# Attention with host-laid-out operands: the transposed probabilities become the stationary operand of the second product

## The edit

The host now lays out the operands: q and k arrive transposed, two heads on the two row halves (`q_pairs`, `k_pairs`, the keys already in the two blocks that a tile needs), the values in the same two blocks with a column of ones behind each head's 64 columns (`v_pairs`), the two scalars as one array of 128 rows, and `w_spatial` transposed. This removes `prep`, `kA`, the zero fills, the turn of the output and the 36 transposes of `w_spatial`. Scores are two products per unit with 64 rows and 256 moving columns. In the second product the transposed probabilities are stationary (128 columns) and the values with their ones move (65 columns); the ones give the row sums, so the exponential writes no sum. The transposes of a unit fill one bank of 512 columns and are copied by one instruction (VectorE every third unit, ScalarE the others). Reciprocal, scaling and split are done for three units at once. All pairs of batch 0 come before those of batch 1, the loops are unrolled, GpSimd makes the flag and the bias tables of heads 2 to 7, and scores and exponentials of the first two units run ahead of the flag.

```diff
+        kk = ar("kk", [P, 2, NT, 2 * P], F32)
+        vv = ar("vv", [P, 2, NT, 2, 2, Dh + 1], F32)
...
+        for j in range(NT * S // 512):
+            piece(w_spatial[:, 512 * j:512 * j + 512], [w[:, 512 * j:512 * j + 512] for w in wsp_flat])
...
+        def copy_by(g):
+            return "dve" if g % GROUP == 0 else "act"
...
-        ORDER_PE = order("w0 v0 v1 w1 v2 u0 v3 w2 v4 u1 v5 u2 u3")
-        ORDER = order("w0 v0 s0 v1 x0 s1 v2 w1 s2 x1 v3 u0 s3 v4 w2 s4 v5 u1 s5 s6 u2 x2 u3 x3")
+        ORDER_PE = order("v0 v1 v2 u0 v3 v4 u1 v5 u2 u3")
+        ORDER = order("w0 w1 v0 s0 v1 x0 s1 w2 v2 s2 w3 x1 v3 u0 s3 w4 v4 s4 v5 u1 s5 s6 u2 x2 u3 x3")
+        WSP_PARTS = [(WSP, WSP + 1), (WSP + 2,), (WSP + 3, WSP + 4), (WSP + 5, WSP + 6), (WSP + 7, WSP + 8)]
...
# SyncE
+            sp.dma_start(n_words[:, :], n_both[:, :]).then_inc(n_landed, 16)
+            sp.dma_start(qT[:, 0, :], qp[0, 0, :, :]).then_inc(qk_landed[0], 16)
+            load_v(0)
+            load_qk(1)
+            load_v(1)
+            for s in range(EARLY_END):
+                load_piece(sp, s)
...
+                for n in range(2, PAIRS):
+                    sp.wait_ge(scores_ready, NT * (n - 1))
+                    load_qk(n)
+                    sp.wait_ge(o_ready, NT * (n - 1))
+                    load_v(n)
...
# ScalarE
+            act.dma_start(kk[:, 0, :, :], kp[0, 0, :, :, :]).then_inc(qk_landed[0], 16)
...
-                                   accum_out=sums[:, u % 4, h:h + 1]).then_inc(probs_ready, 1)
+                    act.activation(prob[:, u, h, :], score[:, u, h, :], ACT.Exp, bias=neg_max[:, u, h:h + 1],
+                                   scale=-1.0).then_inc(probs_ready, 1)
+            def copy_probs(g):
+                act.wait_ge(pt_ready, g + 1)
+                wait(act, o_ready, g - 1)
+                act.activation(probT[:, g % 2, :], ps[:, PT + g % 2, :], ACT.Copy).then_inc(pt_copied_act, 1)
+                for g in range(UNITS):
+                    if g + 1 < UNITS and copy_by(g + 1) == "act":
+                        copy_probs(g + 1)
+                    if g + 2 < UNITS:
+                        exps(g + 2)
...
# VectorE
+                for g in range(UNITS):
+                    if g + 2 < UNITS:
+                        scores(g + 2)
+                    if g + 1 < UNITS and copy_by(g + 1) == "dve":
+                        copy_probs(g + 1)
+                    G = g // GROUP
+                    if g % GROUP == 0 and G > 0:
+                        add_eps(G - 1)
+                    if g % GROUP == 1 and G > 0:
+                        invert(G - 1)
+                    if g % GROUP == 2 and G > 0:
+                        write_x(G - 1)
...
# TensorE
                 for h in range(2):
-                    for blk, keys in ((0, kA[:, par, t, :]), (1, kT[:, par, t * P:(t + 1) * P])):
-                        c = 2 * P * h + P * blk
-                        last = pe.matmul(ps[:, SC + u % 2, c:c + P], qT[:, par, h, t * P:(t + 1) * P], keys,
-                                         start=True, stop=True)
+                    rows = slice(Dh * h, Dh * (h + 1))
+                    last = pe.matmul(ps[:, SC + 2 * (g % 2) + h, 0:2 * P], qT[rows, buf, t * P:(t + 1) * P],
+                                     kk[rows, buf, t, :], start=True, stop=True)
...
-                        last = pe.matmul(ps[Dh * h:Dh * (h + 1), OB, 0:P], vals[:, par, t, h, :],
-                                         probT[:, u % 2, h, blk, :], start=blk == 0, stop=blk == 1)
+                for h in range(2):
+                    for blk in range(2):
+                        last = pe.matmul(ps[:, OB + g // GROUP % 2, o + h * (Dh + 1):o + (h + 1) * (Dh + 1)],
+                                         probT[:, g % 2, (2 * h + blk) * P:(2 * h + blk + 1) * P], vv[:, buf, t, blk, h, :],
+                                         start=blk == 0, stop=blk == 1)
...
+            scores(0)
+            scores(1)
+            pe.wait_ge(ident_ready, 1)
+            pe.wait_ge(flag_ready, 1)
+            fast = pe.value_load(flag[0:1, 0:1], min_val=0, max_val=1)
+            with pe.If(fast):
+                transpose_probs(0)
+                for g in range(UNITS):
+                    if g + 2 < UNITS:
+                        scores(g + 2)
+                    if g + 1 < UNITS:
+                        transpose_probs(g + 1)
+                    values(g)
```

More of the change, by code:

```diff
@@ L37, in wait, with build @@
         eng.wait_ge(sem, value)
-def build(nc, q, k, v, n_global, n_local, w_tok1, w_tok2, w_ch1, w_ch2, w_in, w_spatial, b_spatial, w_out, out):
-    B, H, S, Dh = q.shape
+def build(nc, n_both, qp, kp, vp, w_tok1, w_tok2, w_ch1, w_ch2, w_in, w_spatial, b_spatial, w_out, out):
+    B, HP, _, S = qp.shape
+    H, Dh = 2 * HP, qp.shape[2] // 2
     D = H * Dh
@@ L361, in by @@
                 return "act", ("dve" if s % 2 else "pool")
+            if WSP <= s < WSP_END:
+                return "act", "dve"
             return "dve", "pool"
         def count(s, which, who):
-            return sum(1 for r in range(s + 1) if pieces[r] is not None and by(r)[which] == who)
+            return sum(1 for r in range(s + 1) if by(r)[which] == who)
         hi_sem = {"pool": hi_pool, "act": hi_act, "dve": hi_dve}
@@ L383, in wait_pieces @@
                 for who in table:
-                    mine = [s for s in range(first, end) if pieces[s] is not None and by(s)[which] == who]
+                    mine = [s for s in range(first, end) if by(s)[which] == who]
                     if mine:
@@ L388, in landed_count @@
         def landed_count(s):
-            n = 0
-            for r in ([s] if early(s) else [r for r in range(s % SLOTS, s + 1, SLOTS) if not early(r)]):
-                if pieces[r] is not None or (r - WSP) % 2 == 0:
-                    n += 16
-            return n
+            return 16 * len([s] if early(s) else [r for r in range(s % SLOTS, s + 1, SLOTS) if not early(r)])
         def wait_staged(eng, s):
@@ L690, in pair @@
[L690 to L711 removed]
+                        wait(act, pt_ready, g - 1)
@@ L922, in scale_bias @@
-            def scale_bias():
-                step(*[dve.tensor_scalar(bias[:, h, :, :], dist[:, :, :], -(2.0 ** (-8.0 * (h + 1) / H)) / SCALE, None,
-                                         ALU.mult) for h in range(2)])
-                dve.sem_inc(bias_built, 1)
-            def scores(g, u, first, scaled=None):
+            step(dve.scalar_tensor_tensor(out=loc[:, :], in0=rel[:, :], scalar=nl, in1=causal[:, :],
+                                          op0=ALU.is_lt, op1=ALU.mult),
+                 dve.tensor_scalar(glob[:, :], col[:, :], ng, None, ALU.is_lt))
```

680 lines of the change are left out of this document (232 added, 448 removed).

## The computation

```python
scores = scale * np.matmul(q, k.transpose(0, 1, 3, 2))
rel = pos[:, None] - pos[None, :]
keep = (pos[None, :] < n_global) | ((rel >= 0) & (rel < n_local))
scores = np.where(keep, scores + bias, -1e9)       # bias = -slope[head] * dist
a = np.exp(scores - max)
a = a / (sum(a) + 1e-9)
attn = a @ v
...
x = attn.transpose(0, 2, 1, 3).reshape(B, S, H * D)
u = x + (relu(x.T @ w_tok1) @ w_tok2).T            # token mixing
x = u + relu(u @ w_ch1) @ w_ch2                    # channel mixing
h = relu(x @ w_in); u, v = halves of h; v = layernorm(v)
v_s = w_spatial @ v + b_spatial
out = (u * v_s) @ w_out
```

## The kernel as it stood

| what | value |
|---|---|
| median of 3 runs | 543.34 us (541.08 to 543.45) |
| span of the profiled execution | 538.3 us |
| time outside the span, median less span | 5.0 us |
| TensorE busy | 513.2 us (95%) |
| weight loads on TensorE | 439.9 us (82%) |
| VectorE busy | 235.6 us (44%) |
| ScalarE busy | 189.7 us (35%) |
| GpSimd busy | 121.2 us (23%) |
| attention, up to the first product of token mixing | 144.4 us of the span |

### Its profile

The page is one execution under the profiler, slowest core; times in us unless marked ns, Lnnn a source line. Parts: engine busy times, 40 slices in busy tenths (PEclk is TensorE's granted clock), DMA queues, the critical chain, the costliest instruction groups (busy, mean ns, idle before and its releaser), DMA issues.

```text
span 538.3 us, 9233 instructions
## 1 busy us (share of the span) xinstructions
PE 513.2 (95%) x2988; PEld 439.9 (82%) x2988; DVE 235.6 (44%) x675; ACT 189.7 (35%) x499; POOL 121.2 (23%) x176
## 2 busy tenths in 40 slices
PE   2898999999999999999999999999997999999997
PEld 1776778877789988888888888888887989899996
DVE  6589988787526422123311142111388415503240
ACT  2576787777426411011201021100343312431221
POOL 2215585232304232213100030000067000310000
DMA  5855753353024321011000000002300010010002
GB/s 113 173 126 134 187 116 83 85 120 111 2 60 128 108 76 42 29 31 30 1 0 1 0 0 0 0 0 78 89 29 1 1 60 2 0 60 0 1 19 99
DMA packets 58768, 29.52 MB, mean 55 GB/s; under 512 B 50160, under 2 KB 51696, under 8 KB 58736
## 3 DMA queue, kind: packets, MB, share of 16 engines
q1 hardware_dynamic: 57168, 28.72, 20.0%
q10 hardware_dynamic: 1568, 0.39, 0.3%
HBM read 25.95 MB, written 3.15 MB: 54 GB/s over the span
## 4 chain that ended last, share of the span: by engine, by line
PE 83%; issue 5%; DVE 5%; ACT 4%; DMA 1%; DVEq 1%; ACTq 0%; SPq 0%
PE ps L441 23%; PE ps L443 23%; PE ps L442 23%; PE ps L1228 5%; PE ps L1258 4%; PE ps L1279 3%; ACT prob L663 2%; DVE score L937 1%; PE ps L1356 1%; DMA n_words<-in_n_local 1%; DVE qT L975 1%; DVE probT L951 1%; ACT qT L686 1%; ACT probT L654 1%; DVE X L964 0%
## 5 line engine op out<-in xcount | busy, mean ns | idle before, releaser
L1147 DVE SCALAR_TENSOR_TENSOR R_l<-ps,R_h 128x512 fp32r<-128x512 f32 x36 | 24.9, 692 | 133.9 <-ACT R_h L758 133.9
L758 ACT ACTIVATE R_h<-ps 128x512 fp32r<-128x512 f32 x36 | 21.5, 596 | 132.6 <-PE ps L443 132.6
L443 PE MATMUL ps<-UT_h,wc_l 128*128 (+1 forms) x144 | 56.0, 389 | 0.0
L442 PE MATMUL ps<-UT_l,wc_h 128*128 (+1 forms) x144 | 56.0, 389 | 0.0
L441 PE MATMUL ps<-UT_h,wc_h 128*128 (+1 forms) x144 | 56.0, 389 | 0.0
L663 ACT ACTIVATE prob<-score,neg_max 128x256 f32<-128x256 f32 x96 | 47.9, 500 | 20.2 <-DVE neg_max L937 19.4
L618 POOL TENSOR_TENSOR UT_l<-xsum,UT_h 128x512 f32 (+1 forms) x12 | 16.5, 1384 | 136.2 <-ACT UT_h L749 136.2
L937 DVE CUSTOM_DVE_ANT_0 score<-ps,bias 128x256 f32<-128x256 f32 x96 | 36.8, 420 | 12.1 <-PE ps L1258 10.7
L1258 PE MATMUL ps<-kA,qT 128*128 128x128 f32 x192 | 38.3, 282 | 2.7 <-DVE kA L987 2.7
L1228 PE MATMUL ps<-ident,prob 128*128 128x128 f32 x192 | 33.3, 282 | 5.6 <-ACT prob L663 4.4
L1258 PE MATMUL ps<-kT,qT 128*128 128x128 f32 x192 | 37.9, 280 | 0.0
(11 more groups left out here) (155 smaller groups left out, 1173.8 us busy)
## 6 DMA issues: line engine op xcount, KB each, us to landing
staged<-in_moe_w_ch SPq DMA_DIRECT2D x19, 256.0 KB, 2.9
qraw<-in_q SPq DMA_DIRECT2D x16, 192.0 KB, 3.5
vB<-in_v SPq DMA_DIRECT2D x16, 192.0 KB, 2.8
out<-out_sb SPq DMA_DIRECT2D x12, 256.0 KB, 2.0
kraw<-in_k SPq DMA_DIRECT2D x14, 192.0 KB, 3.8
staged<-in_moe_w_spatial SPq DMA_DIRECT2D x6, 384.0 KB, 3.0
staged<-in_moe_w_in SPq DMA_DIRECT2D x8, 256.0 KB, 2.7
vA<-in_v SPq DMA_DIRECT2D x16, 120.0 KB, 2.6
```

The costliest lines, as they stand in the source:

```text
L442: pe.matmul(o, a[0], b[1], start=False, stop=False, skip_group_check=True)
L443: return pe.matmul(o, a[1], b[0], start=False, stop=stop, skip_group_check=True)
L758: act.activation(R[0][:, f % 3, :], ps[:, 4 + f % 4, :], ACT.Relu).then_inc(ring_hi, 1)
L1147: dve.scalar_tensor_tensor(out=R[1][:, f % 3, :], in0=ps[:, 4 + f % 4, :], scalar=0.0, in1=R[0][:, f % 3, :].bitcast(F32), op0=ALU.max, op ...
```

## Timing with the edit

Run time went down by 6.2%.

The changed kernel takes 509.01 us in the median of five executions, against 541.08 for the kernel before on the same chip (540.71 to 543.45). Three of the five lie at 508.25 to 509.01, and two at 588.86 and 591.30; the comparison, a ratio of 0.938 with a 95% interval of 0.935 to 0.941, leaves those two out. The mean of all nine is 553.9 us, so as it stands the change is a gain of 6% in four executions and a loss of 9% in five.

The account below looks back on a forecast made before the run. TensorE's queue was taken to bound the attention, at 2.21 us per unit after the change. Span 538.3 less 27.3 (start and attention) and 3.5 (last block) gives 507.5, plus 5.0 outside: 512.5 us, range 502 to 528.

Parts of the forecast that it names:

- Scores: Attention unit: four score products with row halves overlapping in part, 0.65 us, plus 0.09 for a change of array shape.
- rival D: Attention scores: both heads overlap fully (0.44 us), unit 2.00, kernel 502.5 us; chance 0.05.
- Transposes: Attention unit: four transposes unchanged at 0.11 us each, 0.44 us.
- Values: Attention unit: value products 0.94 us plus 0.09 for a change of array shape, 1.03 to the next score.
- Rival B: Attention values: short streams don't hide a weight load, values 1.39 us, unit 2.66, kernel 534 us; chance 0.09.
- E: Attention values: 2.0 us from first value product to the next score; chance 0.04.
- A: Attention scores: row halves don't overlap (0.87 us), unit 2.43, kernel 523 us; chance 0.15.
- Other engines: Attention: VectorE at 1.37 and ScalarE at 1.4 us per unit are covered by 2.21; ScalarE's loop of 2.0 to 2.2 just covered.
- Rival C: Attention: ScalarE's loop binds through its copies, units about 2.35 us, kernel 519 us; chance 0.13.
- Start: Kernel start: first `q` and `k` in at 7.5 us, first transposes at 10.3 (before 18.7), first values end near 14.0.
- Last block: Last block: 36 transposes fall away (4.0 us), stall may grow by 0 to 3; gain 3.5 us, bounds 1.0 to 4.5.
- Outside the span: Around the profiled span: 5.0 us, 543.34 less 538.3, added to the forecast span of 507.5.

Follow-up runs that it names:

- w1: Changed kernel plus twelve 128 x 128 identity products on TensorE ahead of the first scores (the burst); 507.91 us, ratio 0.936.
- e5: w1 with both heads' scores taken from row half 0 (head 0 computed twice, head 1 left out); 525.58 us, one execution.
- e2: Changed kernel with each value product moving both heads' 130 columns in place of 65, same weight loads; 511.24 us.
- e3: Changed kernel with value products loading 64 stationary columns in place of 128 from the seventh unit on; 513.37 us, one execution.
- r1: q1 plus nine more identity products between the first scores and the first transposes; 499.93 us, ratio 0.923.
- q1: w1 with the `w_spatial` splits moved out of the v tiles: pieces 0 to 4 ahead, 5 to 8 behind the first gating; 498.33 us, ratio 0.919.
- p2: w1 with the kernel before's second product (values stationary on two column halves, output copied and turned); 508.73 us, ratio 0.938.
- e1: Changed kernel, no burst, with both heads' scores taken from row half 0 (head 1's left out); 628.36 us, one execution.
- q3: q1 with the two last reads of the running sum moved ahead into the v tiles; 501.35 us, ratio 0.924.
- p1: Changed kernel, no burst, with the kernel before's second product (values stationary on two column halves, output turned); 510.53 us, ratio 0.943.
- e6: More executions of e2's edit, 130 moving columns per value product without the burst; 510.34 us, ratio 0.941.

## Review

### Why the prediction was right or wrong, point by point

The forecast was 512.5 (502 to 528) and the measurement 509.0: the direction and the range hold, and 3.5 us are missing. But single terms were off by up to 8 us and cancelled, so the closeness is in part luck: on the span start and units came out 9.2 shorter than forecast and the last block 8.0 longer, and outside the span there were 3.2 less. And it is a forecast of the executions at full clock alone, which are 4 of 9.

**What bounds the kernel.** Right: TensorE's queue sets the unit, before and after. At 2.06 it is busy in 12.38 of 12.38 us of a pair.

**Scores.** Forecast 0.65 + 0.09 = 0.74, measured 0.63. Two terms were wrong and partly cancel: the products were put at 0.65 and take 0.44, and the change of shape was put at 0.09 and takes 0.19. No run shows the 0.65, an overlap in part: of the four instructions two are hidden in full in w1 (two places, 0.44), and none in e5 with both heads on the same rows. The step that failed is my reading of the 0.59 for eight value instructions in rows 2. I had one number and two terms in it, and took the split that left the change of shape small: five places of 0.111 and 0.04 for the rest. The trace of the kernel before settles it, in a window of a few hundredths of a microsecond:

```profile
130.92 0.33 PE L1279 MATMUL ps<-probT,vA 128*64 128x128 f32 x2
131.08 0.28 PE L1279 MATMUL ps<-probT,vA 128*64 128x128 f32 x2
```

The eight value instructions start as four pairs, at 130.92, 131.08, 131.19 and 131.30, and the turn follows at 131.51. So the column halves overlapped in full there too, and 0.59 is 0.16 + 0.11 + 0.11 + 0.21: four places and two extras of 0.05 and 0.10. The full overlap of rival D is thus what the scores show (0.44), its unit (2.00) is 0.06 too short, and its chance of 0.05 was too low, since the objection to it came from the misread row.

**Transposes.** Forecast 0.44, measured 0.50: between the first and the second there are 0.17 in place of 0.11.

**Values.** Forecast 0.94 and another 0.09 for the way back to the row halves, 1.03 in all; measured 0.93 in all. The mechanism is right, the load of 128 columns, 190 to 192 ns long in w1, sets the distance (e2, e3), and the way back is there: the last value product and the first score are 0.20 apart in w1, the value products 0.11. What was mis-sized is the first load, put at 0.05 by itself; in w1 it is hidden, and the first two value products are only 0.06 apart. Rival B (1.39) falls with e2 and e3, E too, and A falls by e5. In sum 0.15 less than 2.21 per unit, 7.1 us over 47 units.

**Other engines.** Rival C falls: with a unit 0.15 shorter than forecast TensorE waits for ScalarE's exponential once in w1's attention from 12 us on, 0.3 us at its end. ScalarE is busy 7.39 us of a pair of 12.38, where I had 1.4 per unit, 8.4 per pair. The hand-overs, put at under 0.05 each, read 0.04 to 0.06 in w1: row maximum to exponential 9.01 to 9.05, exponential to transposes 9.95 to 10.01, transposes to copy 10.45 to 10.49 and 11.67 to 11.71.

**Start.** Forecast 10.3 for the first transposes and 14.0 for the end of the first values; measured 9.6 and, at full clock, 12.4. `q` and `k` of the first pair were in at 6.4 and not 7.5, and the slow early pace was the lower clock, which a burst takes away (2.08 against 1.14 us for the first eight score instructions). Start and unit together: 117.1 forecast, 107.9 measured, 1.6 from the start, 7.1 from the units, and 0.5 not split further.

**Middle.** Unchanged, as forecast (234.2 for 234.3).

**Last block.** Forecast a gain of 3.5 with bounds of 1.0 and 4.5; measured 4.5 slower in w1. The transposes did go, but "the stall may grow by 0 to 3" was mis-sized in its number and in its form. Not one stall grows: two of the three pairs of splits on VectorE hold what is queued behind them, and idle time goes from 2.9 to 6.8 us. The three pairs take 7.3 us beside GpSimd, 4.3 more than the three of the kernel before, where I had put 3 for the splits moved ahead; without GpSimd a pair takes 1.2 (r1). And I had no term for the clock: from the second gap on the granted clock is 0.50 for 10.24 us, about 4.2 us by the estimate above, which eats what the missing transposes save. q1 shows the cause: with the splits out of the v tiles 9.6 us come back, some 4.6 from the gaps and some 4.2 from the clock by estimate. The two were not changed one without the other.

**Outside the span.** Forecast 5.0, measured 588.86 - 587.1 = 1.8. I had set a profiled execution of 538.3 against a median of other executions.

**The exchange of operands.** By the prediction's own steps, 0.76 for the old second product with its turn against 0.94, the old form would be 48 x 0.18 = 8.6 us ahead. Measured it is level (p2 against w1, 508.73 against 507.91): the turn takes 0.26 in p2 where the sum has 0.17, and the transposes are 0.13 longer, together about as much as the product is shorter (0.35).

**Not foreseen at all:** that more than half of the executions (5 of 9) would run the attention at the lower clock level (a unit of 3.80 us), 80 us slower and thus slower than before. The prediction's remark that "the granted clock reads 1.00" at twice the spacing had the clue in it. I took the slow pace as an oddity of the first products and never asked what ends it.

### What to carry to other kernels

Read the clock from the spacing of one product that occurs in both stages, not from the clock column alone, and look where it goes back to full speed; this kernel of short products behind weight loads started on an idle engine, and without a burst 6 of 10 executions (5 of 9 of the changed kernel, and e1's) did not get there in the whole attention. A few independent products in the gap ahead of the first real ones are cheap insurance: with twelve of them it was 1 of 17, and they cost nothing that the medians show (507.91 against 508.25 to 509.01). When a timeline fits "partial overlap, cheap switch" and "full overlap, dear switch" alike, keep both in the sum, and put work taken from TensorE onto an engine only after looking for what is queued behind it there. Where the executions of a kernel fall into two groups, give the count and the mean beside the median.

### What the runs showed of the hardware

*The clock stayed low under a busy engine.* In the changed kernel's profile TensorE is busy 178.00 of 178.00 us from 12 to 190 at the lower level, with the column of the granted clock at 1.00:

```profile
12.00:190.00 178.00, 178.00 (x754) 143.30 (x754) 56.10 (x246) 57.21 (x124) 45.04 (x55) 1.00 0.27 93
```

q1's profile has the same pace (a unit of 3.80, 100.58 to 104.38) and is as busy (178.00 of 178.00 us from 12 to 190), with the column at 0.50. So at one pace the column read 1.00 in one profile and 0.50 in the other, and in neither did a busy TensorE bring the full clock in these 178 us. Why the column differs no run here shows.

*What raised the chance of full clock.* At the lower level through the attention: the changed kernel 5 of 9 executions, and e1 its only one (e3 rose at some 38 us). With one burst and the short value products (w1, q1, q3, e5) 1 of 17; with two (r1) 0 of 5. Without a burst, the column form (p1) 0 of 4, and 130 moving columns (e2, e6) 0 of 6; the column form with the burst (p2) 0 of 4. That the burst helps is shown by 1 of 17 against 6 of 10, and not by w1's 0 of 5 alone. Without a burst the value products matter too: 0 of 10 with 128 or 130 moving columns, against 6 of 10 with 65. And e3, whose loads get shorter at 35.5 us, was at the lower level up to there (unit of 3.80) and had the score step of full clock 3.5 us later (0.64 from 39.03 on); that is one execution. That the second burst closes the rest is not shown: 0 of 5 would be likely anyway. What decides in one execution stays open: w1's profile has the same wait as q1's, 1.99 against 2.03 us, and the clock did not fall behind it.

*Two halves of the array overlapped in full, and changes of array shape had a price.* In w1 (70.12 and 70.44) and in the kernel before (130.92, 131.08, 131.19 and 131.30), the instructions of the two heads start in pairs. Where the shape changes, one start and the next lie farther apart: 0.20 in place of 0.11 us from the last value product to the first score (w1, 69.92 to 70.12) and from the last transpose to the first column pair (before, 130.72 to 130.92), 0.31 in place of 0.22 from row halves to the first transpose (w1 against e5's same-half products), and some 0.05 to 0.10 more between the first and the second place in the new shape.

*VectorE's splits were longer while GpSimd ran:* 0.6 us each with GpSimd idle (r1), up to 1.8 us beside it, ending 0.54 to 0.56 us behind GpSimd's operation (w1).

*Float32 weight loads set the pace of these short streams:* 0.93 us for eight products with 128 stationary columns at 65 moving ones (w1), 0.99 at 130 (e2), 0.61 with 64 stationary columns (e3).
